# First two heads of an attention and mixture-of-experts kernel: copies and pads reordered among the engines, and unread TensorE products of ones added

**Profile.** The page is one execution under the profiler, slowest core; times in us unless marked ns, Lnnn a source line. Parts: engine busy times, 40 slices in busy tenths (PEclk is TensorE's granted clock), DMA queues, the critical chain, the costliest instruction groups (busy, mean ns, idle before and its releaser), DMA issues.

```text
span 1233.2 us, 18242 instructions
## 1 busy us (share of the span) xinstructions
PE 1141.1 (93%) x6652; PEld 1041.9 (84%) x6653; DVE 502.9 (41%) x1019; ACT 405.1 (33%) x759; POOL 255.1 (21%) x260
## 2 busy tenths in 40 slices
PE   2999989993999999999999999669999999999998
PEld 2998989992888898989898988559999999999997
DVE  7456546554334333343333343434333333333322
ACT  2555444530323233332323232323322222222222
POOL 5656575832201010101011010131010010100000
PEclk9999989995899999999999999969999999999999
DMA  8577655510534343525253433341110111100000
GB/s 223 138 193 184 164 135 131 141 50 26 189 114 154 128 149 115 178 87 194 99 182 102 162 129 134 119 145 35 43 30 23 43 35 43 32 28 0 26 1 26
DMA packets 83445, 127.27 MB, mean 103 GB/s; under 512 B 30460, under 2 KB 39676, under 8 KB 83392
## 3 DMA queue, kind: packets, MB, share of 16 engines
q1 hardware_dynamic: 71536, 94.85, 26.5%
q0 software_dynamic: 6480, 21.24, 5.7%
q10 hardware_dynamic: 5376, 10.49, 2.3%
HBM read 86.91 MB, written 30.45 MB: 95 GB/s over the span
## 4 chain that ended last, share of the span: by engine, by line
PE 86%; DVE 5%; POOL 3%; DMA 2%; issue 1%; ACT 1%; SPq 0%; ACTq 0%; POOLq 0%; DVEq 0%
PE bank L1179 23%; PE bank L1181 23%; PE bank L1180 23%; PE bank L1299 7%; PE bank L1214 2%; PE bank L1283 2%; PE bank L1282 2%; PE bank L1226 1%; POOL row_tok L627 1%; PE bank L1351 1%; POOL col_hot L626 1%; PE bank L1408 1%; DMA v_aug<-in_v 1%; PE bank L1262 1%; DMA gb<-y_slots,route_tok 1%
## 5 line engine op out<-in xcount | busy, mean ns | idle before, releaser
L1299 PE MATMUL bank<-v_aug,ex 128*128 128x128 f32 x960 | 133.5, 283 | 6.2 <-DMA v_aug<-in_v 6.2
L1150 DVE SCALAR_TENSOR_TENSOR gg<-tt,bank 128x384 f32<-128x384 f32 x96 | 53.2, 554 | 207.5 <-ACT tt L810 207.5
L1299 PEld LDWEIGHTS bank<-v_aug,ex 128*128 128x128 f32 x960 | 125.9, 197 | 9.0 <-DMA v_aug<-in_v 6.5
L887 DVE TENSOR_REDUCE negmax<-bank 128x1 fp32r<-128x576 f32 (+4 forms) x160 | 83.8, 541 | 104.8 <-PE bank L1214 104.4
L810 ACT ACTIVATE tt<-bank 128x384 f32<-128x384 f32 x96 | 47.2, 492 | 235.3 <-PE bank L1181 235.3
L714 ACT ACTIVATE ex<-bank 128x448 f32<-128x448 f32 (+2 forms) x128 | 60.9, 502 | 96.5 <-PE bank L1283 96.5
L1094 DVE SCALAR_TENSOR_TENSOR ht0l<-bank,ht0h 128x320 fp32r<-128x320 f32 x64 | 30.8, 491 | 141.4 <-ACT ht0h L763 141.4
L1214 PE MATMUL bank<-k_aux,q_aux 96*128 96x288 f32 (+2 forms) x192 | 61.3, 376 | 26.1 <-DVE negmax L887 14.6
L652 POOL COPY idx<-idx_all 128x5 int32 (+1 forms) x9 | 1.7, 187 | 390.2 <-issue 390.2
L1179 PE MATMUL bank<-xth,wa 128*128 128x320 f32 x256 | 80.1, 313 | 1.5 <-DVE xtl L1075 1.5
L1180 PE MATMUL bank<-xtl,wa 128*128 128x320 f32 x256 | 79.6, 311 | 0.0
(11 more groups left out here) (204 smaller groups left out, 2972.9 us busy)
## 6 DMA issues: line engine op xcount, KB each, us to landing
stage<-in_moe_w SPq DMA_DIRECT2D x64, 512.0 KB, 3.8
y_slots<-zeros SPq DMA_DIRECT2D x40, 256.0 KB, 3.8
k_raw<-in_k_t SPq DMA_DIRECT2D x30, 288.0 KB, 5.0
y_slots<-ybuf ACTq DMA_DIRECT2D x8, 768.0 KB, 3.6
v_tr<-in_v_t SPq DMA_DIRECT2D x16, 288.0 KB, 5.0
out<-obuf SPq DMA_DIRECT2D x6, 768.0 KB, 3.3
q_raw<-in_q_t SPq DMA_DIRECT2D x15, 288.0 KB, 4.0
k_aux<-k_hl SPq DMA_DIRECT2D x30, 144.0 KB, 2.3
```

The source lines that it names most:

```text
L887: d.reduce_max(negmax[h % 2][:, at[0], at[1]:at[1] + 1], max_view(t), AX.X, negate=True).then_inc(max_done, 1)
L1150: d.scalar_tensor_tensor(out=gg[f % 2][:], in0=tt[:], scalar=1.0, in1=bank[:, 3 + f % 4, 0:T2], op0=ALU.min, op1=ALU.mult).then_inc(g_read ...
L1299: last = t_.matmul(bank[:, O_BANK + i, t * ON:t * ON + WN], ex[h % 2][:, at:at + P], v_all[pair % 2][:, v_at:v_at + WN], start=c == 0, sto ...
```

**Old kernel.**

| | before |
|---|---|
| time, median of three runs | 1234.73 us (1234.15 to 1236.48) |
| time of the profiled execution | 1234.93 us |
| span of the profiled execution | 1233.2 us |
| busy over the span: PE, DVE, ACT, POOL | 93%, 41%, 33%, 21% |
| PE busy in 10:15, 15:20, 20:25 us | 0.16, 1.22, 1.07 of 5 us |
| DVE busy in the same | 4.96, 4.05, 3.96 of 5 us |
| POOL busy in the same | 4.84, 4.76, 1.73 of 5 us |
| PE busy in 25:30 and 30:35 us | 4.25 and 5.00 of 5 us |
| PE busy in each 5 us from 35 to 70 us | 5.00 of 5 us |
| PE's share of the chain that ended last | 86% |
| mean share of the DMA engines, 10:15, 20:25, 30:35 us | 0.96, 1.02, 0.31 |
| granted TensorE clock, every stretch from 0 to 100 us | 1.00 |
| granted TensorE clock, 100:150, 150:200, 200:300 us | 0.97, 0.93, 0.89 |

**Computes.**

```python
# attention: 4 batches x 8 heads, S = 576, D = 64, causal by blocks of 64
scores = (1 / sqrt(D)) * q @ k.T
scores = where(block_i >= block_j, scores, -1e9)
scores = scores - max(scores, axis=-1)
attn = exp(scores); attn = attn / (sum(attn, axis=-1) + 1e-9)
x = (attn @ v)                       # to rows of 2304 tokens x 512
# mixture of 8 experts, 512 -> 1024 -> 512
noisy = x @ w_gate + log1p(exp(x @ w_noise)) * noise
top2, weights = the two best experts of a token, softmax over the two
y[token] += weight * (relu(x @ w1[e]) @ w2[e])
# dense layer, 512 -> 2048 -> 512
h = y @ w_in
out = (h * clip(h + 3, 0, 6) / 6) @ w_out
```

**Patch.** In the first two heads the second copies of the high parts (`high_copies`) go from VectorE to ScalarE (`early_k`, `early_q`). The pads that VectorE cleared inside the first head's maxima (`other_pads`) are divided: those of q, k, v_tr and ex go to POOL, in front of the mask's rows; those of v_aug stay on VectorE, one buffer behind each of the first two heads' reductions (`clear_v`). The products of v with the gates for the first pair of heads come later: behind the second score piece of the first head instead of behind the first head's maxima, and the second head's maxima wait no longer for them. TensorE multiplies ones by ones, 128 x 128 in bf16, into a bank that nothing reads at that time: 60 times at the start, and 8 times at three places in each of the first two rounds. Loads of v and of the first weights are issued later.

```diff
@@ -441,19 +445,14 @@
             load_qk(0)
             sp.dma_start(gate_raw[:], w_gates).then_inc(gate_loaded, 16)
+            load_qk(1)
             load_vt(0)
-            load_qk(1)
-            load_v(0)
             sp.wait_ge(rows_made, 2)
             for r in range(EARLY, RING):
                 for dst, src in zip((q_aux, k_aux), mask_src):
                     sp.dma_start(dst[AUX:MROW + 1, r, :].bitcast(F32), src).then_inc(rows_sent, 16)
+            load_v(0)
             load_vt(1)
-            load_v(1)
-            sp.wait_ge(rows_sent, 32 * (RING - EARLY))
-            sp.wait_ge(rows_placed, 2 * EARLY)
-            for u in range(STG):
-                load_w((u, u, True), w_src(0, u))
             def load_noise(b):
                 sp.wait_ge(const_ready, 1)
...
@@ -468,6 +467,13 @@
             for h in range(2, BH):
                 copy_parts(h)
                 pair = h // 2
+                if h == 3:
+                    load_v(1)
+                if h == 4:
+                    sp.wait_ge(rows_sent, 32 * (RING - EARLY))
+                    sp.wait_ge(rows_placed, 2 * EARLY)
+                    for u in range(STG):
+                        load_w((u, u, True), w_src(0, u))
                 if h % 2 == 0:
                     if pair + 1 < PAIRS:
                         load_qk(pair + 1)
...
@@ -553,12 +559,21 @@
                 ins.then_inc(const_step, 1)
                 pool.wait_ge(const_step, steps[0])
-            pool.wait_ge(rows_zeroed, 2)
+            g.memset(ones[:], 1.0).then_inc(ones_ready, 1)
+            g.memset(q_lh[:, :, S:SP_].bitcast(F32), 0.0)
+            g.memset(k_hl[:, :, S:SP_].bitcast(F32), 0.0)
+            for i in range(2):
+                g.memset(v_tr[i][:, S:SP_], 0.0)
+                g.memset(ex[i][:, EXC:EXW], 0.0)
+            g.memset(k_aux[0:DH, :, S:SP_].bitcast(F32), 0.0).then_inc(side_pads, 1)
+            pool.wait_ge(side_pads, 1)
             mq, mk = [x[0:32] for x in mask_src]
+            pool.wait_ge(rows_zeroed[0], 1)
             then(g.affine_select(out=mq, in_=mq, compare_op=ALU.is_ge, fill=0.0,
                                  base=0, pattern=[[1, SP_]], channel_multiplier=-P))
             g.affine_select(out=mq, in_=mq, compare_op=ALU.is_ge, fill=0.0,
                             base=BLK - 1, pattern=[[-1, SP_]], channel_multiplier=P).then_inc(rows_made, 1)
+            pool.wait_ge(rows_zeroed[1], 1)
             pool.wait_ge(rows_made, 1)
             then(g.affine_select(out=mk, in_=mk, compare_op=ALU.is_ge, fill=0.0,
                                  base=-BLK, pattern=[[1, SP_]], channel_multiplier=-P))
...
@@ -597,9 +612,7 @@
             for h in range(4):
                 low_parts(h)
-            g.memset(ones[:], 1.0).then_inc(const_step, 1)
-            steps[0] += 1
-            pool.wait_ge(const_step, steps[0])
+            pool.wait_ge(ones_ready, 1)
             then(g.affine_select(out=before[:], in_=ones[:], compare_op=ALU.is_gt, fill=0.0,
                                  base=0, pattern=[[1, P]], channel_multiplier=-1))
             g.memset(nz[:], 0.0).then_inc(const_ready, 1)
...
@@ -722,9 +735,22 @@
                 act.wait_ge(sp_step, b + 1)
                 a.activation(sp_[1][:], sp_[0][:], ACT.Ln, bias=1.0).then_inc(sp_done, 1)
+            def early_k(h):
+
+
+                a.activation(k_aux[0:DH, h, 0:S], k_raw[0][0:DH, h, :], ACT.Copy).then_inc(early_high, 1)
+
+            def early_q(h):
+
+                a.activation(q_lh[DH:P, h, 0:S], q_raw[0][:, h, :], ACT.Copy).then_inc(early_high, 1)
+
             for h in range(3):
                 high_q(h)
+                if h < EARLY:
+                    early_k(h)
                 high_k(h)
+                if h < EARLY:
+                    early_q(h)
                 if h == 0:
                     act.wait_ge(ident_made, 1)
                     a.activation(ident_r[:], ident[:], ACT.Copy).then_inc(ident_ready, 1)
...
@@ -836,42 +862,32 @@
                     dve.wait_ge(rows_made, n + 1)
                     d.tensor_tensor(dst[AUX:MROW + 1, r, :], mask_src[n], mask_src[n], ALU.max).then_inc(rows_placed, 1)
-            def high_copies(h):
-
-
-                wait_loaded(dve, h)
-                for dst, src in ((k_aux[0:DH, h, 0:S], k_raw[0][0:DH, h, :]), (q_lh[DH:P, h, 0:S], q_raw[0][:, h, :])):
-                    d.tensor_tensor(dst, src, src, ALU.max).then_inc(early_high, 1)
-
             for n, (src, fill) in enumerate(zip(mask_src, ((1.0, 0.0, 0.0), (NEG, 1.0, 0.0)))):
                 d.memset(src[0:32], fill[0])
                 d.memset(src[32:33, 0:S], fill[1])
-                d.memset(src[32:33, S:SP_], fill[2]).then_inc(rows_zeroed, 1)
+                d.memset(src[32:33, S:SP_], fill[2]).then_inc(rows_zeroed[n], 1)
             d.memset(q_aux[0:DH, :, S:SP_].bitcast(F32), 0.0)
             for i in range(2):
                 d.memset(negmax[i][:].bitcast(F32), 0.0).then_inc(pads_ready, 1)
             dve.wait_ge(pads_ready, 2)
+            for n in range(2):
+                dve.wait_ge(rows_zeroed[n], 1)
             for h in range(EARLY):
                 mask_rows(h)
-                high_copies(h)
-
-            def other_pads():
-
-                d.memset(q_lh[:, :, S:SP_].bitcast(F32), 0.0)
-                d.memset(k_hl[:, :, S:SP_].bitcast(F32), 0.0)
-                d.memset(k_aux[0:DH, :, S:SP_].bitcast(F32), 0.0)
-                for i in range(2):
-                    d.memset(v_tr[i][:, S:SP_], 0.0)
-                    d.memset(v_aug[i][BLK:P, :, FULL, :], 0.0)
-                    d.memset(v_aug[i][0:BLK, :, FULL, DH:ON], 0.0)
-                    d.memset(v_aug[i][:, :, 0:FULL, DH:ON], 0.0)
-                    d.memset(v_all[i][:, 2 * NT * ON:], 0.0)
-                    d.memset(ex[i][:, EXC:EXW], 0.0).then_inc(pads_ready, 1)
-                dve.wait_ge(pads_ready, 4)
-                for i in range(2):
-                    d.memset(v_aug[i][:, :, 0:FULL, DH:DH + 1], 1.0)
-                    d.memset(v_aug[i][0:BLK, :, FULL, DH:DH + 1], 1.0).then_inc(pads_ready, 1)
-                dve.wait_ge(pads_ready, 6)
+
+            def clear_v(i):
+
+                d.memset(v_aug[i][BLK:P, :, FULL, :], 0.0)
+                d.memset(v_aug[i][0:BLK, :, FULL, DH:ON], 0.0)
+                d.memset(v_aug[i][:, :, 0:FULL, DH:ON], 0.0)
+                d.memset(v_all[i][:, 2 * NT * ON:], 0.0).then_inc(v_cleared, 1)
+                dve.wait_ge(v_cleared, i + 1)
+                d.memset(v_aug[i][:, :, 0:FULL, DH:DH + 1], 1.0)
+                d.memset(v_aug[i][0:BLK, :, FULL, DH:DH + 1], 1.0).then_inc(v_pads, 1)
+                dve.wait_ge(v_pads, i + 1)
+
+            def place_gates():
+
                 dve.wait_ge(gates_zeroed, 1)
                 dve.wait_ge(gate_loaded, 16)
                 for h in range(2):
...
@@ -1035,10 +1051,14 @@
                 row_max(h, 1, 3)
                 row_max(h, 2, 2)
                 row_max(h, 2, 0)
+                row_max(h, 3, 1)
+                if h < EARLY:
+                    clear_v(h)
                 if h == 0:
-                    other_pads()
-                row_max(h, 3, 1)
-                if h % 2 == 0:
+                    place_gates()
+                if h == 1:
+                    v_gates(0)
+                elif h % 2 == 0 and h > 0:
                     v_gates(h // 2)
             for h in range(BH):
...
@@ -1200,6 +1220,7 @@
                             pe.wait_ge(rows_sent, 32 * (RING - EARLY))
                         if h >= 1:
                             pe.wait_ge(max_done, 5 * h)
+                        if h >= 2:
                             pe.wait_ge(vg_done, (h + 1) // 2)
                         if h - 1 in RANK_AT:
                             pe.wait_ge(rank_read, RANK_AT.index(h - 1) + 1)
...
@@ -1219,9 +1240,10 @@
             def v_gates(pair):
                 pe.wait_ge(vt_loaded[pair % 2], 16 * (pair // 2) + 16)
-                pe.wait_ge(max_done, 10 * pair + (2 if pair else 5))
+                pe.wait_ge(max_done, 10 * pair + (2 if pair else 7))
                 if pair == 0:
                     pe.wait_ge(gate_placed, 2)
+                    pe.wait_ge(side_pads, 1)
                 for t in range(NT):
                     last = t_.matmul(flat[:, VG_AT + t * 2 * G2:VG_AT + t * 2 * G2 + WN],
                                      v_tr[pair % 2][:, t * P:(t + 1) * P], gates[:, pair % DC, :],
...
@@ -1273,7 +1295,7 @@
                         if h < EARLY:
                             pe.wait_ge(early_high, 2 * h + 2)
                         if h == 0:
-                            pe.wait_ge(pads_ready, 6)
+                            pe.wait_ge(side_pads, 1)
                     if 4 * h + n >= 3:
                         pe.wait_ge(exp_done, 4 * h + n - 2)
                     for c, q0, q1 in ST_PIECES[n]:
...
@@ -1290,6 +1312,8 @@
                 for t in tiles:
                     if t == 0:
```

(28 more changed lines are left out.)

**Estimate beforehand.** The chain of waits was taken to run through VectorE until about 35 us, then through gapless TensorE. Terms 5.2 + 3.3 + 1 + 1 + 2.5 - 0.5 = 12.5 us gave 1222 us, range 1216 to 1228.

**Effect.** The edit hardly moved the run time (-0.25%).

| | before | after |
|---|---|---|
| time, median of 17 runs each | 1234.9 us (1234.1 to 1237.09) | 1231.6 us (1228.81 to 1236.37) |
| ratio, 95% interval | | 0.9975 (0.9966 to 0.9985) |
| profiled execution, its span | 1234.93 us, 1233.2 us | 1234.16 us, 1232.4 us |
| PE busy in 10:20 and 20:30 us (after: with the products of ones) | 1.38 and 5.31 of 10 us | 7.76 and 8.82 of 10 us |
| PE busy in 40:50 us | 10.00 of 10 us | 6.28 of 10 us |

The kernel became faster by 0.0025 x 1234.9 = 3.1 us (1.9 to 4.2 by the interval), a quarter of the 12.5 us that were forecast.

The account below looks back on a forecast made before the run.

Parts of the forecast that it names:

- The head start: Time gained before about 35 us, mostly on VectorE's part of the chain of waits; all terms summed to 12.5 us.
- The copies, pads and gate products taken off VectorE's path: Early VectorE work leaves the chain of waits: copies 5.2 us, pads and gate copies 3.3 us, gate products counted 1 us.
- the two terms for the unread products: Products of ones from 24.5 to 35 us: 2.5 us gained by shorter TensorE times, 0.5 us lost to bursts in the way.
- the copies: VectorE's four high copies for the first two heads go to ScalarE, idle through most of this stretch: 5.2 us.
- the pads and gate copies: Between 20.64 and 23.99 us, moved behind a reduction that TensorE no longer needs them for: 3.3 us.
- the gate products: Nearly 3 us leave the place before the second head's maxima; 1.2 to 2.5 us return later that round; counted 1 us.
- the mask's rows: They begin about 1 us sooner, VectorE's mask copies may lose some overlap with POOL: 1 us for both.
- The unread products as a gain of 2.5 us less 0.5 us: TensorE reaches shorter times sooner, 24.5 to 35 us: half of 4 to 5 us counted, less 0.5 us for bursts.
- The later weight loads, left out of the sum: Loads fall into rounds of heads 1 and 2, DMA engines at a third; a few us of waiting allowed in the range.
- the way to the other side: Weights before copies, q and k of heads 5 to 7, plus bursts, eat the head start: 1239 us; slower given 0.04.
- The head start reaches the end almost whole: From about 35 us TensorE is busy without a gap and carries the chain, so earlier gains should last almost whole.
- The forecast of the direction: Whole kernel: faster 0.93, the same 0.03, slower 0.04.

**Why the prediction was wrong.**

**The main cause.** The head start was made about as forecast, and two parts of the same change took most of it back. The bursts of eight unread products cost 4.5 us (weights spread and all products 6.4 us under the kernel before, without the bursts 10.9 us); all unread products together cost 3.1 to 3.6 us. The four 512 KB weight loads in front of q and k of heads 6 and 7 (counted from 0) cost 3.3 to 3.8 us. By the intervals each of these differences has 2 to 2.5 us to either side. With the weights spread over heads 4 to 7 and without any unread products the kernel takes 1225.66 us, 10.0 us under the kernel before; with both in it takes 1231.6 us, 3.1 us under.

**The copies, pads and gate products taken off VectorE's path: right, the sum partly by luck.** Without the two terms for the unread products, the forecast came to 10.5 us, and 10.0 us were measured with the weights spread and no products. Inside it terms were off against each other. Up to ScalarE's row of the first head's maxima (the subtracted maximum, which that head's scores wait for) the forecast had 5.2 us for the copies, 3.3 for the pads and gate copies, 3 for the gate products and 1 for the mask's rows, 12.5 us; 14.0 us were won. The first reduction alone starts at 9.92 us instead of 17.64 us, 7.7 us sooner, where copies and mask's rows were counted with 6.2. Then 3.7 us came back by the second head's row instead of 2: the gate products stand in the chain there, and so do the pads of v and the gate copies. Those were said to go behind a reduction that TensorE doesn't need them for; but VectorE works in order, and they stand in front of the second head's first reduction, in the kernel after from 13.20 to 15.64 us, the gate copies alone with 0.19 + 1.35 us.

**The unread products as a gain of 2.5 us less 0.5 us: a step that failed.** They were to bring TensorE sooner to its shorter times. The full clock did come at the start (a burst took 0.62 us at 7.80 us), but TensorE then sat idle for 2.3 us in front of the first head's next product and was busy 0.92 us of the 2.5 us from 7.5 us on. At 12.5 us the clock fell to 0.50 and stayed there to about 22.7 us, with bursts going on, so 384 columns took 0.67 us at 17.92 us; with the bursts taken out and the 60 products left in, it was at 0.50 from about 11.4 to 21.5 us. The bursts did not hold the clock, and at 0.50 each takes 0.88 us in front of products that VectorE is waiting for. Taking all unread products out made the kernel 3.1 us faster; the gain was a cost. About 2.4 us of the bursts' 4.5 us are there by the second head's row, which came 7.80, 8.09 and 9.12 us sooner than in the kernel before in the three profiled executions with bursts and late loads, and 10.35, 10.68 and 11.15 us sooner in the three without. Where the rest arises no run shows. The page "TensorE: Matmul & The Clock Gate" of the Trainium skill says, under "Part 1: The HAM clock gate (the "warmup" mystery)", that "the default state is throttled, and activity releases the throttle"; the trace agrees with the short burst (0.62 us) behind the 60 products and with the fall to 0.50 behind the stretch in which TensorE was mostly idle.

**The later weight loads, left out of the sum: the other step that failed.** That they stand in front of heads' q and k was named, but as the way to the other side, and the sum had nothing for it because the transfer engines of the kernel before were at a third of their time in 30 to 35 us. That idle share belonged to the old order, in which the weights had gone out at 15.58 us. In the new order the engines are at 0.98 from 30 to 35 us: the weights go out at 28.92 us, k lands after 8.7 to 11.5 us instead of 4.6 to 5.1 with the weights spread, ScalarE waits 4.87 us, and TensorE 3.72 us. Behind that wait TensorE's clock was at 0.58 on the mean of 46 to 50 us. ScalarE's row of a head's maxima came 9.4 us sooner than in the kernel before at head 2 and only 3.85 us sooner at head 4 in that execution; by the medians the weights cost 3.3 us.

**The head start reaches the end almost whole: nearly right.** In the kernel with the weights spread and only the 60 products at the start the row is 10.98 us sooner at head 4, 10.51 us sooner at head 31, and the span is 10.9 us shorter. Of the other six profiled executions two lose under 1 us from head 4 to head 31, four lose 2.0 to 3.5 us. With the weights spread and all products in, the steps lie behind two waits of TensorE, 4.31 us for VectorE (busy with the routing) that ends at 116.44 us and 1.84 us for v that ends at 231.31 us, with a mean clock of 0.55 from 117 to 123.5 us and 0.64 from 231 to 235 us. Why the losses differ between the kernels was not tried.

The forecast of the direction held; the time was 3.6 us above the range's upper end. Step by step it went from 10.0 us without either part to 6.4 us with the unread products and to 3.1 us with the weights put together as well.

**What to carry to other kernels.**

When a wait is removed, read again what each load stands in front of: the idle share of the transfer engines in the old profile holds for the old order. Issue large loads one by one, behind the loads that the next rounds need. Filler products on TensorE are work in program order: before adding them, look whether the next product is waited for, and whether the clock's fall in the rows is really prevented by them.

**What the runs showed of the hardware.**

- With the 60 products at the start a burst of eight took 0.62 us at 7.80 us, with the bursts alone 1.08 us at 8.05 us, so TensorE had risen to its full clock early. But it was back at 0.50 from 12.5 us on; when TensorE's own work was dense, the clock came back by about 22.7 us with the products, and the 384 columns took 0.42 us at 25.54 us without any. Nothing that the intervals can tell was won by the early rise (ratio 0.9912 with the 60 products, 0.9919 without).
- The granted clock that the profile prints can be 1.00 at a start that was not at the full clock. In the kernel without products it reads 1.00 from 0 to 40 us, though 448 columns took 0.68 us at 18.76 us and 0.42 us at 26.44 us. The 1.00 in the table of the kernel before is to be read so too, as 384 columns took 0.66 us at 29.87 us and 0.42 us at 37.01 us. There the durations tell the clock, not the printed level.
- The two gate copies (64x64) took 0.41 us together in the kernel before, with POOL idle, and 1.57 us in the kernel after, where POOL was busy 2.34 of each 2.5 us.
